# First product of every small attention group widened from 64 to 128 output rows

**Profile.** How to read it: one execution, slowest core, us unless ns; L and a number is a source line. 1 busy time by engine, 2 the same in 40 slices (tenths; PEclk the granted TensorE clock), 3 DMA queues, 4 the chain that set the end, 5 groups by cost and what they waited for, 6 DMA issues and landing times.

```text
span 1668.5 us, 31535 instructions
## 1 busy us (share of the span) xinstructions
PE 1626.0 (97%) x12297; PEld 1583.9 (95%) x12297; DVE 1034.4 (62%) x1407; ACT 866.7 (52%) x1375; POOL 726.2 (44%) x686
## 2 busy tenths in 40 slices
PE   7889999999999999999999999999999999999999
PEld 5678898999999999999999999999999999999999
DVE  5877778868755556555544776665666864444443
ACT  4665666655544445544444665554665653433432
POOL 2543433449776664322120376777676510010010
PEclk9999999999999999999999999999999999999999
DMA  9676676644565555989997856647648976666664
GB/s 179 140 188 151 165 188 168 162 148 141 186 226 193 201 207 182 341 302 315 312 312 285 302 212 230 225 176 254 220 176 304 383 239 208 197 220 208 197 220 133
DMA packets 334692, 366.98 MB, mean 220 GB/s; under 512 B 185104, under 2 KB 300560, under 8 KB 331344
## 3 DMA queue, kind: packets, MB, share of 16 engines
q1 hardware_dynamic: 322976, 334.69, 63.6%
q0 software_dynamic: 7104, 28.84, 4.8%
q10 hardware_dynamic: 4464, 1.44, 0.5%
HBM read 200.80 MB, written 164.10 MB: 219 GB/s over the span
## 4 chain that ended last, share of the span: by engine, by line
PE 82%; DVE 4%; issue 3%; DMA 3%; POOL 3%; SPq 3%; ACT 2%; DVEq 0%; ACTq 0%; POOLq 0%
PE bx L934 12%; PE by L934 12%; PE bx L936 12%; PE bx L935 12%; PE by L935 12%; PE by L936 12%; PE att L934 2%; PE att L936 2%; PE att L935 2%; DMA hl_b<-h_scratch 2%; DVE tx L1454 1%; SPq L539 1%; PE att L909 1%; PE att L900 1%; PE att L858 1%
## 5 line engine op out<-in xcount | busy, mean ns | idle before, releaser
L934 PE MATMUL bx<-tx,wr 128*128 128x384 f32 x840 | 288.1, 343 | 3.4 <-ACT gb L1130 2.0
L934 PE MATMUL by<-tx,wr 128*128 128x384 f32 x840 | 288.2, 343 | 1.3 <-DVE ub L1479 0.8
L936 PE MATMUL by<-tx,wr 128*128 128x384 f32 x840 | 281.9, 336 | 0.0
L935 PE MATMUL by<-tx,wr 128*128 128x384 f32 x840 | 281.8, 336 | 0.0
L936 PE MATMUL bx<-tx,wr 128*128 128x384 f32 x840 | 281.7, 335 | 0.0
L935 PE MATMUL bx<-tx,wr 128*128 128x384 f32 x840 | 281.5, 335 | 0.0
L1505 DVE TENSOR_TENSOR hl_d<-hl_d 128x1536 fp32r<-128x1536 f32 x84 | 148.4, 1797 | 120.2 <-ACT hl_d L1210 120.2
L1505 DVE TENSOR_TENSOR hl_b<-hl_b 128x1152 fp32r<-128x1152 f32 x84 | 115.1, 1380 | 116.7 <-ACT hl_b L1210 115.8
L1210 ACT ACTIVATE hl_d<-hl_d 128x1536 fp32r<-128x1536 f32 x84 | 122.6, 1482 | 99.6 <-DMA hl_d<-u_scratch 99.6
L934 PEld LDWEIGHTS bx<-tx,wr 128*128 128x128 f32 x840 | 158.4, 189 | 8.6 <-issue 3.5
L934 PEld LDWEIGHTS by<-tx,wr 128*128 128x128 f32 x840 | 158.5, 189 | 6.1 <-DVE ub L1479 2.0
(11 more groups left out here) (184 smaller groups left out, 4248.6 us busy)
## 6 DMA issues: line engine op xcount, KB each, us to landing
hl_d<-u_scratch SPq DMA_DIRECT2D x84, 768.0 KB, 4.5
hl_b<-h_scratch SPq DMA_DIRECT2D x84, 576.0 KB, 6.3
u_scratch<-ut SPq DMA_DIRECT2D x48, 576.0 KB, 3.7
h_scratch<-ht SPq DMA_DIRECT2D x36, 576.0 KB, 3.6
u_scratch<-ub SPq DMA_DIRECT2D x96, 192.0 KB, 2.8
u_scratch<-ub SPq DMA_DIRECT2D x48, 384.0 KB, 2.5
h_scratch<-vb SPq DMA_DIRECT2D x72, 192.0 KB, 3.3
h_scratch<-vb SPq DMA_DIRECT2D x36, 384.0 KB, 3.1
```

What stands on the lines that cost most here:

```text
L934: pe.matmul(dst, w_hi, m_hi, start=start, stop=False, skip_group_check=not opens)
L935: pe.matmul(dst, w_hi, m_lo, start=False, stop=False, skip_group_check=not opens)
L936: return pe.matmul(dst, w_lo, m_hi, start=False, stop=stop, skip_group_check=not opens)
```

**Timings so far.**

| what | value |
|---|---|
| median of 3 runs | 1663.35 us (1662.81 to 1670.3) |
| profiled execution, own time | 1670.3 us |
| its span | 1668.5 us |
| TensorE busy (PE) | 1626.0 us, 97% of the span |
| VectorE / ScalarE / GpSimd busy | 1034.4 / 866.7 / 726.2 us |
| mean granted TensorE clock | 0.995 |

**Task.**

```python
# attention in chunks of 64, for each of 8 batches, 8 heads, 9 chunks
scores = scale * np.matmul(q_c, k_c.transpose(0, 1, 2, 4, 3))
scores = scores - np.max(scores, axis=-1, keepdims=True)
attn = np.exp(scores)
attn = attn / (np.sum(attn, axis=-1, keepdims=True) + 1e-09)
out = np.matmul(attn, v_c)
# x: [4608, 512] tokens, then two feed-forward networks
xn = x / np.sqrt(np.mean(x * x, axis=-1, keepdims=True) + 1e-06) * rms_g
x = (silu(xn @ w_gate) * (xn @ w_val)) @ w_out          # d_ff 1536
h = x @ w_in                                            # d_ff 2048
out = (h * np.clip(h + 3.0, 0.0, 6.0) / 6.0) @ w_out2
```

**Patch.** The first product of each group (head 0, chunk 0) now takes 128 columns of the stationary operand instead of 64, and so writes all 128 partitions of its part of the PSUM bank. The next product (head 0, chunk 1) then writes partitions 64 to 127 of that same part again, with the values that belong there. Everything else stays.

```diff
-        def rows_of(c):
-            return slice(c * CH, (c + 1) * CH)
+        def rows_of(h, c):
+            return slice(0, P) if h == 0 and c == 0 else slice(c * CH, (c + 1) * CH)
...
             for h in range(H):
                 e, j = h % 2, h // 2
                 for c in range(2):
-                    rows = rows_of(c)
+                    rows = rows_of(h, c)
                     mi = c * HJ + j
                     mm = pe.matmul(score_bank(n)[rows, e, j * CH:(j + 1) * CH], qkT[e * CH:(e + 1) * CH, 0, mi * CH:mi * CH + rows.stop - rows.start],
                                    qkT[e * CH:(e + 1) * CH, 1, mi * CH:(mi + 1) * CH], start=True, stop=True)
...
-                    rows = rows_of(c)
+                    rows = rows_of(h, c)
                     prT = pr[:, 1, :].rearrange("p (j t) -> p j t", j=HJ)
                     mm = pe.matmul(banks[rows, e, j * (DH + 1):(j + 1) * (DH + 1)], prT[e * CH:(e + 1) * CH, j, rows],
                                    vv[e * CH:(e + 1) * CH, c * HJ + j, :], start=True, stop=True)
```

**Effect.** Run time went up by 0.72%.

| | before | after |
|---|---|---|
| median | 1664.91 us (1662.81 to 1670.3, 4 runs) | 1677.38 us (1675.87 to 1680.59, 4 runs) |
| ratio after / before | | 1.0072, 95% interval 1.0046 to 1.0097 |
| span of the profiled execution | 1668.5 us | 1675.8 us |
| TensorE busy | 1626.04 us | 1645.62 us |
| TensorE idle (span less busy) | 42.5 us | 30.2 us |

A forecast was written before the change was run, and what follows sets the result against it. The prediction took TensorE to bound the kernel where the change acts (58 to 357 us). About 90 ns in each of 72 groups, 6.5 us, less 2 us hidden in idle time, left +4.5 us: 1668 us, between 1662 and 1676.

The forecast's parts named there:

- the delay per group: In 72 scores and attend groups, the second product must follow the widened first: about 90 ns each, 6.5 us in all.
- the case that ends faster: Step from full-array product to small ones, cheaper through a wider tile: 72 groups save 0.1 us each, about 1656 us; 0.05.
- what disappears: First twelve groups among other waits, woven groups meeting TensorE idle time: 2 us of the added 6.5 us taken off.
- The way to the other side: Wider tile makes each group's entry from full-array products cheaper by 0.1 us, about 1656 us; faster by over 0.5%: 0.05.

**Why the prediction missed.**

The prediction was +4.5 us (1668 us, range 1662 to 1676); measured were +12.0 us, 1677.38 us. The direction was right and the size was not. Most of the weight, 0.62, lay on a change within 0.5%; 0.33 on slower by more than that, which is what happened.

**The main cause.** A product of 64x128 ahead of fifteen of 64x64 makes TensorE change the shape of its tiles inside the group. Nothing narrow starts for 0.36 us: 0.160 us from the wide product's first record to its second and 0.202 us more to the first narrow one, after which the group runs as it always did. That lengthened each group of 16 products by 0.354 us between first and last start and by 25.8 us of busy time over 72 groups. About half of it, 12.0 us by the medians, is the slowdown; the rest took the place of waits. In the two profiles TensorE's idle time shrank by 12.3 us, its whole busy time grew by 19.6 us and the span by 7.3 us; against a second profile without wide products, with the same products in another order, the three are 12.9, 23.5 and 10.6 us.

**The step that failed: the delay per group.** The prediction said that the widened product takes the left and the right quarter of the array, that the next one must follow it, and that this costs 39 ns at least, 218 ns (the length of a narrow record) at most, taken as 90 ns. Measured is 354 ns, beyond the upper bound. The bound was wrong in its mechanism: it counted the wait of one product for one quarter, where every narrow product waits, on whichever quarter. With the products reordered so that the next two used the other half of the rows and another PSUM bank, the group took 0.832 us, where it takes 0.831 us with the wide product in its old place and 0.477 us without one; with two wide products side by side 0.832 us; with the wide product in the middle of the group 0.990 us. Those three together fit a price per change of shape, and neither a held quarter nor a price per wide product. The Trainium skill states the rule without a price, in "TensorEngine Tiling (Array Packing)", Key Properties: "Changing tiling mode (not just tile) drains the TensorE". This case agrees: 0.354 us a group at its head, 0.513 us in its middle. How much of the 0.354 us is the wide product's own run and how much is the emptying was not measured apart.

**The warning in the rows of before.** The step from a full-array product to the narrow ones and back was on the chain already: 0.38 us for the first big product after a group against 0.17 to 0.18 us for its neighbours, which is 0.2 us more. The prediction used it only for the case that ends faster. Read as the price of a change of shape, it gives an estimate of 0.2 us or more for a second change inside the group, 72 x 0.2 = 14 us at least, and not the 6.5 us that were taken.

**The second error, the other way: what disappears.** The prediction took 2 us off for idle time that the work can fill. It also put 7.3 us of the 15.6 us between 58 and 357 us ahead of attend; the 7.3 us are those of the whole execution, and in that stretch they are 6.6 us, which changes nothing in its sum. Between the two profiles TensorE's idle time fell by 12.3 us: in the waits for the exponentials (10.8 to 8.5 us), of attend for nothing shown (7.3 to 1.9 us), for the normed rows (5.8 to 3.7 us) and, behind the attention, for the halves of the hidden operand (2.9 to 1.4 us). The short waits that count as busy come on top. By the medians about 13.8 of 25.8 us disappeared, where 2 of 6.5 us had been forecast. With the same share an added work of 6.5 us would have left about 3.0 us, an estimate, and not 4.5; so the two errors partly cancelled, and that the time came within 1.4 us of the upper end of the range is luck.

**Where the cost arises.** Widened in blocks 20 to 35 alone, 32 groups and 11.4 us of work, the kernel took 6.7 us longer (4.3 to 9.0); in blocks 0 to 19 alone, 40 groups and 14.2 us, 6.0 us longer (2.8 to 9.2). The expectation that the early groups would be nearly free, +1 to +3 us, did not come out, although their stretch had the idle time (14.4 us between 58 and 194 us). A likely reason is that the added work also lengthens chains of scores, softmax and transposition that TensorE itself waits for; that is argued from the kernel's structure, not shown by a run. Nor was it settled why the part after the attention became 2 to 4 us shorter in every kernel with wide products.

**The way to the other side.** A cheaper entry for a wide tile, 1656 us, did not show: the entry was 0.18 us on the chain before and after (0.268 us from the last full-array start to the first of the group in both), and the exit 0.38 and 0.37 us.

**What to carry to other kernels.**

Keep small products of one tile shape together. In this kernel an odd one among them held up all behind it, even those on free parts of the array; two of the odd shape side by side cost what one cost. To estimate such a change, look in the trace for the nearest change of shape that the kernel already makes, and then ask separately how much idle time the engine has to take the added work in.

**What the runs showed of the hardware.**

- Narrow products of 64x64 in float32 leave two records each; four run side by side, their starts 7 ns apart, and a new round of four starts every 0.058 us, the second one 0.107 us after the first. Rewriting half of a PSUM region by the very next product had no price that could be seen beside this: with two other products between them the group took the same time. A kernel that takes the overlap in PSUM away was not tried.
- The granted clock in the first 58 us was 0.94 in the profiles before and after, but 0.85 with only the early blocks widened and 0.82 with the wide product in the middle, where a half-speed stretch (1.2 of 2.4 GHz) that began near 31 us ran on for 17 and 20 us instead of 7. In it a group with the wide product first took 1.43 us from first to last start, one with it in the middle 1.64 us, and a group without one 0.82 us. The other eleven executions with only the early blocks widened had a mean clock of 0.994 to 0.997 over the whole span, where the profiled one had 0.993, so it does not explain their median. It does not touch the main result, whose two profiles agree in the first 58 us.
- Kernels that are the same up to block 20 began it at 194.1 and 188.9 us, and one that differs only in the order of products at 191.1 us. Single profiles of this kernel are thus no measure for differences of about 5 us; for those the medians with their intervals are needed.
